# Expert rows turned by VectorE from pieces of 96 numbers, and an earlier choice of the first pair of tiles

### Which function is being tuned?

```python
def _moe_ref(x, modality_id, w_gate, modality_bias, w1, w2):
    logits = x @ w_gate + modality_bias[modality_id]
    e_idx = np.argmax(logits, axis=1)
    ...                       # gate_w: softmax at e_idx
    for e in range(E):        # E = 8, D = 384, F = 1024
        mask = e_idx == e
        h = np.maximum(x[mask] @ w1[e], 0.0)
        out[mask] = gate_w[mask, None] * (h @ w2[e])

def _moe2_ref(x, w_skip, w_gate, w1, w2):
    do_compute = x @ w_skip > 0
    ...                       # the same on these rows, added to x; the others stay x
```

### What does the change do?

The rows of a block are read a second time, from DRAM into `xq`, in pieces of 96 numbers: 32 partitions take one quarter (96 numbers) of each row, so four transfers fill 128 partitions. VectorE turns blocks of 32 x 32 of it into `xT`; TensorE's transposes, ScalarE's copies and their two banks are dropped. The first expert weights are laid out on the host in the matching order of their rows. The plain rows (`xs_sb`) are read in full in the second stage only; in the first one only token and gate are read. The first pair's expert and row are computed from the rows of four chunks (`first`), which is before the other two early pairs are chosen, and the first two turns stand in VectorE's attention program. Counts are now also taken after four chunks.

```diff
+    def first(self, dve, consts):
 
         v, E = self.nc.vector, self.E
         then = self.then
+        then(dve, v.tensor_scalar(self.u[:], self.count[:], 256.0, None, ALU.is_ge))
+        then(dve, v.tensor_tensor_scan(self.end[:], consts.ones[0:1, 0:E], self.u[:], 0.0, ALU.mult, ALU.add))
+        then(dve, v.scalar_tensor_tensor(out=self.given[:], in0=self.end[:], scalar=1.0, in1=self.u[:], op0=ALU.is_equal,
+                                         op1=ALU.mult))
+        then(dve, v.tensor_tensor(self.low[:], self.given[:], consts.number[:, 0:E], ALU.mult))
+        then(dve, v.tensor_tensor(self.at[:], self.given[:], consts.base_row[:], ALU.mult))
+        then(dve, v.tensor_reduce(self.expert_f[:, 0:1], self.low[:], AX_X, ALU.add))
+        then(dve, v.tensor_reduce(self.row_f[:, 0:1], self.at[:], AX_X, ALU.add))
+        then(dve, v.tensor_copy(self.expert[0][:, 0:1], self.expert_f[:, 0:1]))
+        v.tensor_copy(self.row[0][:, 0:1], self.row_f[:, 0:1]).then_inc(self.first_ready, 1)
...
+        def first_rows(k):
+            if k == 0:
+                dve.wait_ge(tp_full, 4 * B * NCH)
+            turn(dve, k)
...
+            src = (rows, rows2)[k // BLOCKS]
+            n = len(tiles(k))
+            if k >= 2:
+                sp.wait_ge(xT_ready, k - 1)
+            for i in range(P // Q):
+                sp.dma_start(xq[i * Q:(i + 1) * Q, k % 2, 0:n * P // Q, :],
+                             src[bass.ds(row, n * P), i * Q * KD:(i + 1) * Q * KD].rearrange("(j q) d -> q j d", q=Q)
+                             ).then_inc(xq_loaded[k % 2], 16)
+            cols = slice(0 if k >= BLOCKS else DM, WIDTH)
             for t, g in enumerate(tiles(k)):
                 if g >= R:
                     sp.wait_ge(row_sent[g % R], 16 * (g // R))
-                sp.dma_start(xs_sb[:, g % R, :], (rows, rows2)[stage(g)][bass.ds(row + t * P if t else row, P), :]
+                sp.dma_start(xs_sb[:, g % R, cols], src[bass.ds(row + t * P if t else row, P), cols]
                              ).then_inc(xs_loaded[g % R], 16)
...
-        sp.wait_ge(tables[0].early_ready, 1)
+        sp.wait_ge(tables[0].first_ready, 1)
         e0 = expert_of(0)
         load_w1(0, e0)
-        att.rows_sent(sp, att.chunks - 1)
+        att.rows_sent(sp, att.chunks - 2)
         load_x(0)
         load_w2(0, e0)
+        sp.wait_ge(tables[0].early_ready, 1)
         e1 = expert_of(1)
         load_w1(1, e1)
+        att.rows_sent(sp, att.chunks - 1)
+        load_x(1)
         load_w2(1, e1)
-        load_x(1)
         load_x(2)
...
+    def turn(dve, k):
+
+        n = len(tiles(k)) * P
+        dve.wait_ge(xq_loaded[k % 2], 16 * (P // Q) * (k // 2 + 1))
+        if k >= 2:
+            dve.wait_ge(h_full, fills(k - 1))
+        nc.vector.transpose(xT[:, k % 2, :, 0:n].rearrange("p c (j q) -> p j c q", q=Q),
+                            xq[:, k % 2, 0:n // Q, :].rearrange("p j (c q) -> p j c q", q=Q)).then_inc(xT_ready, 1)
...
+                if g == tiles(k)[0] and k != KNOWN_BLOCK:
+                    turn(dve, k + 2)
...
-        def x_transposes(g):
-            pe.wait_ge(xs_loaded[g % R], 16 * (g // R + 1))
-            if g >= 2:
-                pe.wait_ge(xT_ready, g - 1)
-            for c in range(KD):
-                last = nc.tensor.transpose(xp[g % 2][:, c * P:(c + 1) * P], xs_sb[:, g % R, c * P:(c + 1) * P], att.ident[:])
-            last.then_inc(xT_full, 1)
...
+            pe.wait_ge(xT_ready, k + 1)
...
-        laid[first] = inputs[first].reshape(E, DM // P, P, F).transpose(0, 2, 1, 3)
+        laid[first] = inputs[first].reshape(E, 4, DM // P, P // 4, F).transpose(0, 1, 3, 2, 4).reshape(E, P, DM // P, F)
...
@@ VectorE, attention @@
         route_slot(3)
+        first_choice()
...
         logits(5, 2)
+        first_rows(0)
         logits(5, 3)
...
         route_before(5)
+        first_rows(1)
         route_ranks(5)
...
```

More of the change, by code:

```diff
@@ L99, in __init__ @@
         self.low = sb("low", [1, E])
+        self.given = sb("given", [1, E])
         self.at = sb("at", [1, E])
@@ L114, in __init__ @@
         self.step, self.counted = sem("step"), sem("counted")
+        self.takes = 0
+        self.first_ready = sem("first_ready")
         self.early_ready, self.tails_ready, self.late_ready = sem("early_ready"), sem("tails_ready"), sem("late_ready")
@@ L130, in take @@
         self.nc.vector.tensor_tensor(self.count[:], routed, consts.base_row[:], ALU.subtract).then_inc(self.counted, 1)
-        dve.wait_ge(self.counted, 1 + last)
-    def early(self, dve, consts):
+        self.takes += 1
+        dve.wait_ge(self.counted, self.takes)
+    def first(self, dve, consts):
         v, E = self.nc.vector, self.E
         then = self.then
+        then(dve, v.tensor_scalar(self.u[:], self.count[:], 256.0, None, ALU.is_ge))
[8 more added lines that the diff above has]
+        v.tensor_copy(self.row[0][:, 0:1], self.row_f[:, 0:1]).then_inc(self.first_ready, 1)
@@ L137, in early @@
+    def early(self, dve, consts, chosen):
+        v, E = self.nc.vector, self.E
+        then = self.then
+        n = EARLY - chosen
+        base = consts.base_row
         then(dve, v.tensor_scalar(self.u[:], self.count[:], 1.0 / 256, 255.0 / 512, ALU.mult, ALU.subtract))
         then(dve, v.tensor_scalar(self.u[:], self.u[:], ROUND, ROUND, ALU.add, ALU.subtract))
+        if chosen:
+            base = self.pat
+            then(dve, v.tensor_tensor(self.u[:], self.u[:], self.given[:], ALU.subtract))
+            then(dve, v.scalar_tensor_tensor(out=base[:], in0=self.given[:], scalar=256.0, in1=consts.base_row[:],
+                                             op0=ALU.mult, op1=ALU.add))
@@ L139, in early @@
         then(dve, v.tensor_tensor_scan(self.end[:], consts.ones[0:1, 0:E], self.u[:], 0.0, ALU.mult, ALU.add))
         then(dve, v.tensor_tensor(self.start[:], self.end[:], self.u[:], ALU.subtract))
-        then(dve, v.tensor_scalar(self.low[:], self.start[:], float(EARLY), None, ALU.min))
-        then(dve, v.scalar_tensor_tensor(out=self.taken[:], in0=self.end[:], scalar=float(EARLY), in1=self.low[:],
+        then(dve, v.tensor_scalar(self.low[:], self.start[:], float(n), None, ALU.min))
+        then(dve, v.scalar_tensor_tensor(out=self.taken[:], in0=self.end[:], scalar=float(n), in1=self.low[:],
@@ L143, in early @@
                                          op0=ALU.min, op1=ALU.subtract))
-        then(dve, v.scalar_tensor_tensor(out=self.at[:], in0=self.start[:], scalar=-256.0, in1=consts.base_row[:],
+        if chosen:
+            then(dve, v.tensor_tensor(self.taken[:], self.taken[:], self.given[:], ALU.add))
+        then(dve, v.scalar_tensor_tensor(out=self.at[:], in0=self.start[:], scalar=-256.0, in1=base[:],
                                          op0=ALU.mult, op1=ALU.add))
-        cols = slice(0, EARLY)
@@ L147, in early @@
-        self.place(dve, cols, EARLY, consts.number[:, 0:EARLY], self.start, self.end, self.at, consts.rows256[:, 0:EARLY])
+        cols = slice(EARLY - n, EARLY)
+        self.place(dve, cols, n, consts.number[:, 0:n], self.start, self.end, self.at, consts.rows256[:, 0:n])
         then(dve, v.tensor_scalar(self.expert_f[:, cols], self.expert_f[:, cols], float(E - 1), None, ALU.min))
-        then(dve, v.tensor_copy(self.expert[0][:], self.expert_f[:, cols]))
-        v.tensor_copy(self.row[0][:], self.row_f[:, cols]).then_inc(self.early_ready, 1)
+        then(dve, v.tensor_copy(self.expert[0][:, cols], self.expert_f[:, cols]))
@@ L152, in place @@
+        v.tensor_copy(self.row[0][:, cols], self.row_f[:, cols]).then_inc(self.early_ready, 1)
     def place(self, dve, cols, n, number, start, end, at, rows):
@@ L1186, in act_program, with dve_program @@
         gate_sums(5)
-    def dve_program(dve):
+    def dve_program(dve, turn):
         steps = [0]
@@ L1353, in route_ranks @@
                                     ALU.mult).then_inc(ranks_read, 1)
-            if c >= NCH - 2:
-                dve.wait_ge(routed, c - NCH + 3)
+            if c >= NCH - 3:
+                dve.wait_ge(routed, c - NCH + 4)
                 table.take(dve, routed_ps[0:1], consts, c == NCH - 1)
@@ L1365, in route_slot, with first_choice @@
                 table.late(dve, consts)
+        def first_choice():
+            table.first(dve, consts)
         def early_table():
-            table.early(dve, consts)
+            table.early(dve, consts, True)
+        def first_rows(k):
+            if k == 0:
+                dve.wait_ge(tp_full, 4 * B * NCH)
+            turn(dve, k)
         for pad in (state_in[:], v_in[:, :, H, :], gw_sb[:, :, E:STREAM]):
@@ L1812, in updates @@
                 pe.wait_ge(ranks_read, c)
-                if c == NCH - 1:
-                    pe.wait_ge(table.counted, 1)
+                if c >= NCH - 2:
+                    pe.wait_ge(table.counted, c - NCH + 3)
             for h in range(H):
@@ L2228, in experts @@
     HOT = 3
+    Q = 32
     N = out.shape[0]
```

(32 more changed lines are left out.)

### What does the profiler show before the change?

One profiled execution on the slowest core, in us unless ns is written; L12 is line 12 of the kernel. 1 busy time (PEld: TensorE's weight loads), 2 busy tenths in 40 slices (PEclk: granted clock), 3 DMA queues, 4 the chain that ended last, 5 costly groups with the idle time before them and its releaser, 6 DMA issues. The chain is left out here.

```text
span 999.0 us, 15640 instructions
## 1 busy us (share of the span) xinstructions
PE 957.9 (96%) x5482; PEld 770.2 (77%) x5482; DVE 488.6 (49%) x1600; ACT 352.7 (35%) x628; POOL 173.5 (17%) x213
## 2 busy tenths in 40 slices
PE   2898999999997999999999999999999999999998
PEld 0677889899997777778777877787787778777785
DVE  8889989888532665646564666563000000000000
ACT  7989868897432222122122212121111111111110
POOL 6323151524111101110001010101101000101011
PEclk9999999999998999999999999999999999999999
DMA  5423253313126756566656675666567557765650
GB/s 207 143 64 97 72 152 88 97 53 93 49 80 228 282 195 242 214 233 222 237 198 230 213 247 192 223 229 235 210 218 257 198 209 248 260 225 204 252 206 16
DMA packets 40389, 182.80 MB, mean 183 GB/s; under 512 B 6694, under 2 KB 20365, under 8 KB 29944
## 3 DMA queue, kind: packets, MB, share of 16 engines
q1 hardware_dynamic: 34808, 167.58, 48.5%
q0 software_dynamic: 5504, 14.22, 3.8%
HBM read 163.49 MB, written 20.92 MB: 185 GB/s over the span
## 5 line engine op out<-in xcount | busy, mean ns | idle before, releaser
L2562 PE MATMUL cum<-e_xT,e_w_sb 128*128 128x256 f32 (+1 forms) x1920 | 333.1, 333 | 0.7 <-ACT e_xT L2385 0.7
L2578 PE MATMUL sc<-e_w_sb,e_hT 128*128 128x384 f32 x992 | 329.3, 487 | 0.0
L2562 PEld LDWEIGHTS cum<-e_xT,e_w_sb 128*128 128x128 f32 x1920 | 300.2, 191 | 35.5 <-issue 1.0
L2578 PEld LDWEIGHTS sc<-e_w_sb,e_hT 128*128 128x128 f32 x992 | 184.5, 190 | 117.9
L2392 ACT ACTIVATE e_hT<-cum 128x512 f32<-128x512 f32 x124 | 74.0, 597 | 402.9 <-PE cum L2562 402.9
L2505 DVE SCALAR_TENSOR_TENSOR e_xs_sb<-sc,e_xs_sb 128x384 f32<-128x384 f32 x31 | 19.1, 617 | 286.9 <-PE sc L2578 286.9
L2444 DVE CUSTOM_DVE_ANT_0 e_product<-e_xs_sb,e_gwb 128x384 f32<-128x384 f32 x279 | 135.8, 551 | 0.0
L2512 POOL DMA_INDIRECT rows_dram<-e_xs_sb,e_slot x31 | 33.9, 1095 | 309.0 <-DVE e_slot L2481 305.6
L2518 POOL DMA_INDIRECT out_x<-e_xs_sb,e_token x31 | 30.5, 984 | 285.4 <-DVE e_token L2503 265.0
L1797 PE MATMUL yp<-state_in,qkT 96*128 96x96 f32 x384 | 73.9, 274 | 1.3 <-POOL state_in L642 1.2
L1799 PE MATMUL yp<-v_in,prob 128*128 128x96 f32 x384 | 74.2, 275 | 0.0
(11 more groups left out here) (276 smaller groups left out, 967.2 us busy)
## 6 DMA issues: line engine op xcount, KB each, us to landing
e_w_sb<-in_moe_w SPq DMA_DIRECT2D x80, 1536.0 KB, 6.8
e_xs_sb<-rows_dram SPq DMA_DIRECT2D x62, 193.0 KB, 6.0
a_in<-in_a SPq DMA_DIRECT2D x24, 384.0 KB, 3.4
qk_in<-in_qk SPq DMA_DIRECT2D x24, 384.0 KB, 3.5
v_in<-in_v SPq DMA_DIRECT2D x24, 192.0 KB, 2.4
rows_dram<-filler SPq DMA_DIRECT2D x20, 193.0 KB, 2.7
e_gwb<-in_moe_gates SPq DMA_DIRECT2D x1, 1728.0 KB, 7.6
rows_dram<-e_xs_sb,e_slot POOLq DMA_INDIRECT x31, 4.7
```

The source lines that it names most:

```text
L2562: last = nc.tensor.matmul(hp[i % 2][:, (f % w) * n * P:(f % w + 1) * n * P], w1_sb[:, k % 2, c, f * P:(f + 1) * P], xT[:, k % 2, c, 0:n * ...
L2578: last = nc.tensor.matmul(yp[g % 2], hT[:, f, t * P:(t + 1) * P], w2_sb[:, k % 2, f, :], start=(f == 0), stop=(f == KF - 1))
```

### How fast was the old version?

| | us |
|---|---|
| median of 3 runs | 1004.88 (1000.05 to 1005.36) |
| the profiled execution | 1000.95 |
| its span | 999.0 |
| TensorE busy (PE) | 957.9 |
| VectorE busy (DVE) | 488.6 |
| ScalarE busy (ACT) | 352.7 |
| GpSimd busy (POOL) | 173.5 |

### Did it help?

The edit saved 2.5% of the run time.

The kernel after takes 977.92 us in the median of 4 runs (975.43 to 980.72), against 1002.95 us before (1000.05 to 1005.36), where a fourth run has joined the three of the table above. The ratio is 0.9752, with a 95% interval of 0.9706 to 0.9799, so about 25 us are gone. In the profiled executions the span fell from 999.0 to 973.6 us, by 25.4 us.

What follows compares the result with a forecast made beforehand. The prediction took TensorE to bound the kernel from the first expert block on. It summed 1001 to 1005 us, less 25 for transposes, plus 3 for stalls, to 979 us, 8 times in 10 between 970 and 993 us.

Steps and rivals of the forecast that it cites:

- The first term: Expert blocks: six transposes per pair leave TensorE, 0.82 us per pair, 0.41 us per tile, 25.4 us over 62 tiles.
- the second: Attention: small table operations and VectorE's turns for the first two blocks cost 1 to 4 us of stalls, 3 in the sum.
- The bound: From the first expert block on, TensorE sets the end, so work leaving it shortens the span by its full length.
- The start of the experts: Where attention still needs VectorE, table operations and the first two blocks' turns cost 1 to 4 us; no gain was named.
- ScalarE's copies: Expert rows: the copies out of the banks go too, but were said to end no wait of note.
- VectorE's price: Expert blocks: a turn costs 1.1 us per pair, 0.55 us per single tile, some 17 us per stage, with time free.
- The pieces: Weights' queue in the experts: about 31,700 more short packets fit, up to about 0.11 us each before loads become the limit.
- 1025 us: Experts: pieces at 0.13 us or more make weights late and TensorE idle; slower by over 0.5% had chance 0.11.

### Why was the prediction right, and which of its terms were not?

The forecast was 979 us with a range of 970 to 993; measured were 977.92 us. The direction and the size were right, and the size in part by luck. Against 25.4 us off TensorE less 3 us of stalls in the forecast, the traces show 19.4 us off TensorE and 6.1 us more from the start of the experts. The first term was 6.0 us too high, the second 9.1 us too low, and they all but cancel. The sum as it was written (1001 to 1005, less 25, plus 3) also gives 979 to 983 us, of which the forecast took the low end.

**The bound: right.** It said that TensorE sets the end wherever the experts run, so that its work comes off in full. In the stretches read, TensorE is busy for every microsecond before and after, and putting the transposes back on it, with all else of the new kernel kept, lengthened the experts' part by 19.4 us.

**The main cause is the transposes gone from TensorE: 19.4 of the 25.4 us by which the span fell.** The forecast took 25.4 us for this, and that term was mis-sized. It read 0.82 us for six transposes from the timeline, which is the length of the group from its first start to its last modelled end. Its end overlaps the start of the next stream. What TensorE gets back is the distance of starts, 353.14 to 353.80 us: 0.66 us, 0.33 us per tile. And the first pair's two tiles stood in the gap ahead of the experts, which is counted below, so 60 tiles count here and not 62. The run with the transposes put back measured 0.32 us per tile.

**The start of the experts: the step that failed.** The forecast allowed 1 to 4 us of stalls from the table operations and the first turns, and saw no gain there. There were both. The forecast also said that ScalarE's copies end no wait of note; one of them ended a wait of 0.66 us here. Before, TensorE waited 3.8 us for the first rows, transposed them, and waited 0.66 us for ScalarE's copy; from attention's last gate logits to the first hidden layer it was 6.88 us, and in the idle time the granted clock fell from 1.00 to 0.50, so that the hidden layer took 11.98 us instead of 10.55. The load of these rows was issued at 314.54 us before and at 281.21 us after, as the first pair is chosen a chunk earlier. The new kernel needs 0.74 us for that gap, at a clock of 1.00. That is 6.14 + 1.43 = 7.6 us gained. Against it, attention from a mark near 181 us to its last gate logits took 130.99 us before and 132.46 us after: 1.5 us lost. The nine small operations on the first choice hold VectorE from 261.56 to 263.27 us in the trace after, and TensorE then waits 1.13 us for VectorE's `prob`; a kernel with VectorE's turn but without the earlier choice took 130.99 us again. (The other 0.3 us was not traced.) This loss lies inside the 1 to 4 us allowed for stalls. The sum is 19.4 + 7.6 - 1.5 = 25.5 us, against 25.4 us of span. With the transposes put back on TensorE and the rest kept, 6.1 us of gain were left between the marks, which is 7.6 - 1.5.

**The two halves need each other.** With the earlier choice alone, and TensorE still turning the rows, the kernel took 996.83 us (ratio 0.9944), 4.1 us better between the marks of the traces: the wait for rows went, transposes and copy stayed. With VectorE's turn alone it took 982.44 us (ratio 0.9805), 17.7 us better between the same marks: TensorE waited 6.78 us for the first turned rows, and its hidden layer took 13.14 us at a granted clock of 0.80. Alone they give 21.8 us, together 25.5 us, because only together do the rows stand turned when attention ends.

**VectorE's price: right in kind, a little high for a pair and a little low for a single tile.** 1.1 and 0.55 us were estimated for a pair and a single tile; measured were 0.97 and 0.58 us, 31.8 us in all. The 384 numbers more take 0.40 us more, about 1 ns each, as in VectorE's multiplications of the same sizes in this trace (0.55 and 0.95 us). The trace fits the Trainium skill, "Vector Engine (DVE) Microarchitecture Reference", section 3.8, whose 32 x 32 transposition passes one element per cycle per lane. TensorE waits for no turn in the new kernel; it did so only where the first pair was chosen late (6.78 us).

**The pieces: right that they would fit, and the danger was smaller than feared.** The forecast gave them 0.11 us each before they would hurt, and 1025 us at 0.13 us. Its 29 us for three tiles were too short, as a pair and a single tile took 33.1 us in the trace before (386.02 to 419.10 us). By the queue's 56.4% alone that leaves 0.15 us for each of 1,536 pieces. No working stands behind the 1025 us. By the queue's share, 48.5% of 16 engines over 999.0 us before and 56.4% over 973.6 us after, 34,304 more packets cost 1,034 us of engine time, an estimate of 0.030 us each. The pieces are 31,744 of these packets; the other 2,560 are 16 for each of the 160 new transfers. (The first stage's row loads shrank at the same time, so a piece costs slightly more than that; and the same packets took 8,656 us instead of 8,786 in the kernel with the transposes put back, so the 1,034 us are good to about 130.) The rows of the kernel before and of the kernel after are:

```profile
q1 hardware_dynamic: 34808, 167.58, 48.5%
...
q1 hardware_dynamic: 69112, 173.69, 56.4%
```

With every piece read a second time, into DRAM, the time was 975.34 us, no longer than without, and TensorE waited for none of it. These second reads cost the queue only about a third of what the first ones do, so they show room for more packets, not for twice the pieces. The Trainium skill, "DMA: Bandwidth & Descriptors", section Specifications, puts the smallest transfer for full rate at 512 B. A piece has 384 B, and whatever rate it loses stayed hidden here.

### What carries over to other kernels?

Price work that leaves a saturated TensorE by the distance from its start to the start of what follows, not by the length of its group: here 0.66 us against 0.82 us. Where one engine has full stretches, look also at its one idle place, because an idle time is paid twice, in the gap and in the clock of the work behind it (6.88 us of gap, 4.45 us of it idle, and 1.4 us of slower products here). If rows are turned away from TensorE, their first load has to be known early enough, or the gap comes back longer than it was (7.68 us where the first pair was chosen late).

### What did the runs show of the hardware?

- TensorE's transposes of 128x128 f32 have a mean duration of 273 ns in the profile, yet six of them in a row move the next stream by 0.66 us, 0.11 us each. The Trainium skill, "TensorE: Matmul & The Clock Gate", Part 4, gives about 275 ns for one in a kernel, for bf16; the trace has the same duration for f32, but the price in a full stream is the 0.11 us.
- 34,304 short packets more on the queue, in DRAM-to-DRAM copies, raised its time from 8,786 to 9,161 us (58.9% of 16 engines over 972.1 us), about 0.011 us each. The experts' part took 649.50 us with and without them. As the queue's time differs by up to 130 us between kernels with the same packets, the 0.011 us are rough.
- An idle time of 4.45 and of 6.78 us ahead of the experts left a mean granted clock of 0.88 and 0.80 over the first hidden layer; where only 1.15 us were idle, it ran at 1.00. A short idle time did not always leave the clock up: in the middle of attention, waits of 1.02 and 1.27 us were followed by some 10 us at the lower level in the trace with the earlier choice alone, while waits of 1.01 and 1.18 us at the same place in the trace of the kernel before were followed by none.
